# Attention scores of the first head pair from whole fp32 values instead of three split products

**Profile.** How to read it: one execution, slowest core, us unless ns; L and a number is a source line. 1 busy time by engine, 2 the same in 40 slices (tenths; PEclk the granted TensorE clock), 3 DMA queues, 4 the chain that set the end, 5 groups by cost and what they waited for, 6 DMA issues and landing times.

```text
span 735.9 us, 14243 instructions
## 1 busy us (share of the span) xinstructions
PE 714.7 (97%) x4962; PEld 588.1 (80%) x4962; DVE 507.7 (69%) x1065; ACT 463.9 (63%) x934; POOL 354.1 (48%) x473
## 2 busy tenths in 40 slices
PE   7779999999999999999999999999999999999998
PEld 4337777677777666789889998998899899989997
DVE  7996777777777888738814868784178758705841
ACT  7998777777778777767516752763367437516720
POOL 0004555554569898755564625562155355504500
PEclk9999999999999999999999999999999999999999
DMA  6886232222362222133310241211022422201002
GB/s 178 217 207 149 65 104 75 68 67 76 98 230 75 67 67 69 42 102 127 118 42 30 86 143 72 73 58 58 1 78 67 158 73 68 76 0 58 30 10 76
DMA packets 56886, 63.64 MB, mean 86 GB/s; under 512 B 22128, under 2 KB 48240, under 8 KB 56816
## 3 DMA queue, kind: packets, MB, share of 16 engines
q1 hardware_dynamic: 56384, 62.65, 28.6%
q10 hardware_dynamic: 432, 0.09, 0.1%
HBM read 42.67 MB, written 9.44 MB: 71 GB/s over the span
## 4 chain that ended last, share of the span: by engine, by line
PE 82%; DVE 11%; issue 3%; ACT 2%; DMA 1%; POOL 0%; ACTq 0%; DVEq 0%; POOLq 0%
PE f_ps L1372 20%; PE z_ps L1303 19%; PE v_ps L1265 10%; PE y_ps L1303 10%; DVE feats L936 7%; PE so_ps L1211 7%; PE x_ps L1303 5%; PE ty_ps L1222 4%; PE tx_ps L1232 3%; PE so_ps L1206 2%; PE tx_ps L1245 1%; ACT probs L754 1%; DVE sum_eps L976 1%; DVE neg_scores L961 1%; PE tx_ps L1235 1%
## 5 line engine op out<-in xcount | busy, mean ns | idle before, releaser
L1303 PE MATMUL z_ps<-xc,wc 128*128 128x384 f32 x864 | 165.5, 336 | 0.6 <-DVE wc L1018 0.5
L1303 PEld LDWEIGHTS z_ps<-xc,wc 128*128 128x128 f32 x864 | 150.5, 188 | 4.0 <-ACT keep L781 1.6
L754 ACT ACTIVATE probs<-neg_scores,neg_max 128x576 f32<-128x576 f32 x144 | 110.8, 770 | 46.0 <-DVE neg_max L961 45.6
L586 POOL TENSOR_SCALAR probs<-probs,recip 128x512 f32<-128x512 f32 x144 | 99.0, 699 | 79.5 <-DVE recip L981 79.5
L961 DVE CUSTOM_DVE_ANT_0 neg_scores<-so_ps,bias 128x576 f32<-128x576 f32 x128 | 92.2, 755 | 5.3 <-PE so_ps L1194 3.9
L613 POOL TENSOR_TENSOR wc<-t_raw,wc 128x512 fp32r<-128x512 f32 x37 | 48.8, 1318 | 87.6 <-ACT wc L773 87.6
L1303 PE MATMUL y_ps<-xc,wc 128*128 128x384 f32 x432 | 86.6, 334 | 0.5 <-DVE sig L1034 0.5
L781 ACT ACTIVATE keep<-z_ps 128x384 f32<-128x384 f32 x108 | 52.9, 490 | 52.3 <-PE z_ps L1303 51.7
L1372 PE MATMUL f_ps<-wo_h,h_h 128*128 128x512 f32 x210 | 82.1, 391 | 0.7 <-issue 0.7
L599 POOL TENSOR_TENSOR t_raw<-w_stage 128x512 f32<-128x512 f32 x36 | 50.4, 1399 | 66.2 <-DVE wc L1018 66.2
L1372 PE MATMUL f_ps<-wo_h,h_l 128*128 128x512 f32 x210 | 82.0, 391 | 0.0
(11 more groups left out here) (125 smaller groups left out, 1427.0 us busy)
## 6 DMA issues: line engine op xcount, KB each, us to landing
qk_whole<-in_qk SPq DMA_DIRECT2D x16, 608.0 KB, 4.7
w_stage<-in_w_gate SPq DMA_DIRECT2D x18, 512.0 KB, 3.5
w_stage<-in_w_val SPq DMA_DIRECT2D x18, 512.0 KB, 3.6
bias<-bias_rows SPq DMA_DIRECT2D x12, 576.0 KB, 5.1
out<-out_sb SPq DMA_DIRECT2D x17, 256.0 KB, 2.0
v_main<-in_v SPq DMA_DIRECT2D x32, 128.0 KB, 2.3
x_whole<-attn_transposed SPq DMA_DIRECT2D x9, 384.0 KB, 6.0
wo_whole<-in_w_out SPq DMA_DIRECT2D x6, 512.0 KB, 4.6
```

Source lines behind the costliest of these rows:

```text
L586: nc.gpsimd.tensor_scalar(row, row, recip[:, stat(s, place)], 1.0, ALU.mult, ALU.mult).then_inc(normed, 1)
L754: nc.scalar.activation(probs[s % RING][:, place, :], neg_scores[:, shift_place(s, place), :], ACT.Exp, bias=neg_max[:, stat(s, place)], sc ...
L1303: last = nc.tensor.matmul(quad_ps[bank][n % 2][:, 0:CH], wc[:, n % 2, wl, W_PARTS.index(wp), t, :], xc[:, X_PARTS.index(x), xl, t, :], sta ...
```

**Starting point.**

| | before |
|---|---|
| time, median of 3 | 737.66 us (737.61 to 739.21) |
| the profiled execution | 737.71 us, span 735.9 us |
| busy TensorE / VectorE / ScalarE / GpSimd | 714.7 / 507.7 / 463.9 / 354.1 us |
| bias stage, VectorE busy from 27 to 56 us | 29.00 of 29.00 us |
| bias stage, TensorE busy from 27 to 56 us | 23.03 of 29.00 us |
| granted TensorE clock, every stretch from 6 to 93.6 us | 1.00 |

**Computes.**

```python
B, H, S, D = 4, 8, 576, 64
scores = (1/sqrt(D)) * q @ k.T
rel = pos[:, None] - pos[None, :]
x = log1p(abs(rel)) / log1p(max(pos[:, None], 1))
bias = relu(x[..., None] @ w1 + b1) @ w2          # w1: 1 x 32, w2: 32 x 8
scores = scores + bias                            # the same bias for all 4 batches
attn = softmax(scores)
x = attn @ v                                      # 2304 tokens x 512
out = (sigmoid(x @ w_gate) * (x @ w_val)) @ w_out # d_ff 1536
```

**Modification.** The first pair's q and k are no longer split: its scores are one fp32 product of the whole values instead of three fp32r products, and wait for the load alone. The two instructions on ScalarE and the two on VectorE that split it are gone from the bias stage. The three products by the identity after the scores of steps 0 and 1 (`FILLERS`) are gone. The second and later pairs are split as before.

```diff
-FILLERS = 3
-QK_UNITS = (7, 11)
...
-                pool.wait_ge(qk_high, len(QK_PARTS) + part + 1)
+                pool.wait_ge(qk_high, part + 1)
...
             for u in range(UNITS):
-                if u in QK_UNITS:
-                    high_qk(0, QK_UNITS.index(u))
                 if u + 1 < UNITS:
                     relu_feats(u + 1)
                 copy_bias(u)
...
-                dve.wait_ge(qk_high, 2 * pair + part + 1)
+                dve.wait_ge(qk_high, 2 * (pair - 1) + part + 1)
...
             for u in range(UNITS):
-                if u - 2 in QK_UNITS:
-                    low_qk(0, QK_UNITS.index(u - 2))
                 max_feats(u)
...
                 terms = ((high, high), (high, low), (low, high))
+                if pair == 0:
+
+                    terms = ((qk_whole[0], qk_whole[0]),)
                 if m == 0:
 
-                    pe.wait_ge(*((qk_low_1, 2) if pair == 1 else (qk_low, 2 * max(pair, 1))))
+                    pe.wait_ge(*((qk_in[0], 16) if pair == 0 else (qk_low_1, 2) if pair == 1 else
+                                 (qk_low, 2 * (pair - 1))))
...
                 if s < STEPS:
                     scores(s)
-                if s < 2:
-
-                    for n in range(FILLERS):
-                        nc.tensor.matmul(v_ps[:, 0:P + REM], ident, ident_wide[:, :], start=True, stop=True)
```

**After the run.** New time over old: 0.9979, so close to no change.

| | before | after |
|---|---|---|
| time, median of 11 runs each | 737.83 us | 736.57 us |
| ratio to before, 95% interval | | 0.9979 (0.9969 to 0.9988) |
| the profiled execution | 737.71 us, span 735.9 us | 736.29 us, span 734.5 us |
| granted TensorE clock of the runs | 1.00 | 1.00 in all 11 |

The kernel is 0.2% faster. Single executions of one kernel spread over more than 1.5 us (after, 736.14 to 737.76), so the size is read from the ratio with its interval: 1.0 - 0.9979 of 737.8 us is 1.5 us, and its interval 0.9 to 2.3 us. The two medians differ by 1.26 us, inside that interval. One of the 11 executions of the kernel before took 3949.48 us, where the other ten took 737.54 to 739.21; without it the median would be 737.82 us.

The account below looks back on a forecast made before the run. VectorE's gapless chain was taken to bound the bias stage and TensorE most of what follows: 737.7 minus 1.4 (bias stage) minus 0.1 (steps) gives 736.2 us, 8 times in 10 between 734.9 and 737.6 us.

Parts of the forecast that it names:

- The bias stage: Bias stage: four splitting instructions leave full VectorE and ScalarE, so the stage and its last store end about 1.4 us earlier.
- the fear that full DMA queues would eat the gain: Last bias stores: if DMA queues are too full to take them earlier, less than 1.4 us is won.
- The missing products by the identity: Steps 0 and 1: about 1.1 us less each; net 1.4 us shorter together, ending in step 2's wait for the store.
- whether the store binds at all: First addition of step 2: if the last store does not hold it, up to 1.3 us more, 735.0 us.
- The first steps: First pair's steps: 0.1 us shorter in sum; steps 2 to 4 about even, dearer scores against an earlier start.
- The price of the fp32 scores: First pair's scores: 288 columns about 0.5 us as fp32 against 0.39 us as fp32r, some 0.4 us more a step.
- the strongest way to a slower kernel: First steps: TensorE pauses, its clock falls from 2.4 to 1.2 GHz, about 740.2 us; chance of slower 0.05.

**Why the prediction was right, and where a term was off.**

Forecast were 736.2 us and a range of 734.9 to 737.6 us, within 0.3% as the likeliest; measured are 736.57 us and a ratio of 0.9979 (0.9969 to 0.9988).

**The main cause.** The kernel is faster because the four instructions that split the first pair's q and k are gone from a stage in which VectorE never pauses. With them alone put back the time is 737.82 us instead of 736.57, and the ratio to the kernel before 0.9998 (0.9988 to 1.0007): all of the gain is gone.

**The bias stage, forecast 1.4 us.** Right, a little small. Two instructions stood on VectorE's chain for 0.80 and 0.60 us; from its first feature to the first score the stage went from 55.72 to 54.22 us, 1.50 us, and it started 0.05 us earlier. The last store was issued 1.55 us earlier and took 5.9 us to land as before, so the fear that full DMA queues would eat the gain did not come true. That ScalarE had to lose its two instructions as well is argued and not tested: it was busy 28.75 of 29.00 us from 27 to 56 us before the change and is busy all of the 29.00 after it, and no run took the two off one engine alone.

**The missing products by the identity, forecast to end in the wait for the last store.** Right. Steps 0 and 1 were to get 1.4 us shorter if left alone: the first score of step 2 came 1.44 us earlier, counted from the first score (5.63 to 4.19 us), and the first addition of the bias in step 2, which waits for the store, only 0.02 us earlier (7.03 to 7.01). With only these products taken out of the kernel before, the scores of step 2 came 1.86 us earlier and the addition that needs the store started at 67.95 instead of 67.90 us. With the addition freed from the store in the changed kernel, it came 1.5 us earlier from the first score on.

One reading behind this step was wrong. The prediction took the store to have landed 5.07 us after its issue, 1.07 us ahead of the addition, and so left open whether the store binds at all. Those 5.07 us are a piece of the chain of waits that ends at another instruction; from issue to landing the store took 5.9 us, before and after. It landed at about 67.7 us before and 66.1 us after the change, and the addition started some 0.2 us later each time (67.90 and 66.33). In the kernel before the store held the addition only just: step 2's scores alone would have let it start at about 67.6 us, an estimate from their start at 66.50 and the 1.11 us that step 1 took from its first score to its addition (63.95 to 65.06).

**The first steps, forecast 0.1 us shorter with steps 2 to 4 "about even".** This term missed: they got 0.15 us longer (13.23 to 13.38 us from the first score to pair 1), all of it behind the addition of step 2. From there to the scores of step 3, 0.27 us are won, as TensorE has the identity's products out of its way. Step 3 then gives 0.27 us back (3.09 to 3.36 us), and this the prediction did not have: the scores of its second head wait for an addition that stands behind the store. With the store's wait taken off, step 3 took 3.10 us again. Step 4 gives back another 0.17 us, and there it is the dearer scores: 1.24 us as fp32, 1.06 as fp32r. The sum, -1.55 and +0.15, is -1.40 us, as the spans have it.

**The price of the fp32 scores, forecast 0.4 us more a step of four half tiles (288 columns of one head each).** Near what was measured, but not by its own working. Three products of 192 columns in 1.24 us make 0.62 us for 288 columns and not "about 0.5"; set against 0.39 us, that is 0.9 us a step. It also compares a time to the end of the last product with a spacing of starts. To the end of the last product, two half tiles took 1.24 us as fp32 and 1.06 as fp32r in step 4, and the first addition starts 1.27 us after the first score where it started after 1.10: 0.17 to 0.18 us for two, some 0.35 us for four. That 0.4 was so close is luck. The Trainium skill counts four passes for a true fp32 product ("FP8 and Floating Point Precision", "TensorE Precision Notes"), against three fp32r products here. The trace agrees in direction and not in full: two extra passes at the spacing of 0.13 us would be 0.26 us, an estimate, and 0.18 was measured.

**What was called the strongest way to a slower kernel** was that TensorE pauses without the identity's products and its clock falls, to 740.2 us. It did not happen, the clock was 1.00 in all 11 runs, but the danger was nearer than its chance of 0.05 said: with only these products taken out of the kernel before, the mean clock was below 1.00 in all 7 runs and the time was 740.13 us. That this is the 740.2 us of the forecast is chance: it was to be 4 us above 736.2, and it is 2.3 us above 737.85, with the clock at 0.50 for 6.8 us. The fp32 scores stand in for the identity's products: with fp32 scores, no such products and the split in place the clock stayed at 1.00 in 10 of 10 runs. The prediction had treated the dearer scores as a cost alone. Why they do it stays open. A pause of TensorE is not enough to bring the clock down: with fp32 scores and the addition freed from the store, one of 0.71 us left it at 1.00, where with fp32r scores it fell behind one of 0.67.

**How the parts add up.** Without the split -1.5 us; fp32 scores and no products by the identity together about 0 (ratio 0.9998). Inside the changed kernel the missing products are worth 0.6 to 0.7 us (13.94 instead of 13.38 us from the first score to pair 1, and 737.25 instead of 736.57 us, with them put back). Beside these products the fp32 scores cost 0.7 us (13.94 against 13.23 us in the kernel before). From the first score on that is 0.71 for the scores less 0.56 for the products, the 0.15 us by which the steps got longer.

**What to carry to other kernels.**

In a stage where an engine never pauses and makes the chain of waits, look for instructions that can be taken off it: here 1.40 us of them shortened the stage by 1.50 us, with the next fullest engine relieved too, and the work behind kept the gain. In a chain of waits a DMA piece may end at another instruction than the one that needs the transfer; take its landing from the DMA view. Work that computes nothing may still hold the clock up: before it is taken out, ask what TensorE will do in its place, and look at the granted clock stretch by stretch, since a fall of 6.8 us shows as 0.995 in the mean. When two waits end within some tenths of a microsecond of each other, moving one gives only that difference: a store's wait that held an addition for 1.5 us was worth 0.26 us, because TensorE came to the next scores no earlier.

**What was not expected of the hardware.**

- 0.67 us of idle time on TensorE, in a stretch of 1.60 us in which it was busy for 0.93, was followed some 1.6 us later by a clock of 0.50 for about 6.8 us. The scores ahead of it were fp32r products. With fp32 scores ahead, 0.71 us of idle time in a stretch of 1.60 us in which it was busy for 0.89 left the clock at 1.00. In the bias stage, where it is busy 23.03 of 29.00 us with a short pause in each unit, the clock stays at 1.00.
- Two heads' fp32 products on separate halves of the rows overlap when both may run: four products (eight instructions) in 1.25 us, where two products over all rows take 1.24, and four took 2.16 where a wait kept the heads apart.
- The executions of the kernel before lie on two levels, 737.5 to 738.1 us and 738.9 to 739.3 us. In the profiled execution of the kernel without the store's wait, at 737.81 us against its median of 736.37, over 1 us went between 7 and 12 us, where VectorE waited 0.84 and 0.36 us for the first units' products; why was not looked into.
